# Token tiles of 384 rows, one PSUM bank per block of h, and a two-block program for an expert's last tile

**Trace summary.** One profiled execution on the slowest core, in us unless ns is written; L12 is line 12 of the kernel. 1 busy time (PEld: TensorE's weight loads), 2 busy tenths in 40 slices (PEclk: granted clock), 3 DMA queues, 4 the chain that ended last, 5 costly groups with the idle time before them and its releaser, 6 DMA issues.

```text
span 1463.0 us, 34393 instructions
## 1 busy us (share of the span) xinstructions
PE 1448.7 (99%) x11832; PEld 1291.9 (88%) x11832; DVE 978.5 (67%) x2493; ACT 780.0 (53%) x1547; POOL 265.8 (18%) x299
## 2 busy tenths in 40 slices
PE   9999999999999999999999999999999999999997
PEld 7889998889988999889999999998888888888886
DVE  7888878889888888888766666665333333333332
ACT  7677767677766777765444444444333333333332
POOL 1011111111111111112322222125112121211212
PEclk9999999999999999999999999999999999999998
DMA  5311030211321121032454443323111111111110
GB/s 122 102 53 45 30 102 29 67 32 43 107 70 33 33 83 35 31 103 74 145 193 137 136 134 125 107 98 129 46 42 56 47 59 43 44 52 38 57 45 26
DMA packets 59771, 108.02 MB, mean 74 GB/s; under 512 B 18807, under 2 KB 33666, under 8 KB 59644
## 3 DMA queue, kind: packets, MB, share of 16 engines
q1 hardware_dynamic: 41100, 47.46, 11.6%
q0 software_dynamic: 18544, 58.96, 11.5%
HBM read 75.61 MB, written 32.31 MB: 74 GB/s over the span
## 4 chain that ended last, share of the span: by engine, by line
PE 97%; DVE 1%; issue 1%; DMA 0%; ACT 0%; POOL 0%; POOLq 0%; ACTq 0%; DVEq 0%
PE pO L1585 34%; PE pS L1893 11%; PE pO L1901 10%; PE pS L1574 10%; PE pO L1841 9%; PE pS L1858 8%; PE pO L1903 5%; PE pM L1893 4%; PE pT L1884 1%; PE pO L1594 1%; PE pM L1657 1%; PE pT L1776 1%; PE pO L1758 0%; PE pO L1732 0%; PE pS L1745 0%
## 5 line engine op out<-in xcount | busy, mean ns | idle before, releaser
L741 ACT ACTIVATE R<-pS 128x512 f32<-128x512 f32 (+1 forms) x400 | 213.6, 589 | 169.6 <-PE pS L1574 169.6
L1585 PE MATMUL pO<-AH,VH 64*128 64x512 f32 (+1 forms) x1520 | 303.6, 382 | 0.0
L1585 PE MATMUL pO<-AL,VH 64*128 64x512 f32 (+1 forms) x1520 | 303.5, 382 | 0.0
L1585 PE MATMUL pO<-AH,VL 64*128 64x512 f32 (+1 forms) x1520 | 303.0, 381 | 0.0
L1184 DVE TENSOR_TENSOR AL<-A,AH 128x512 fp32r<-128x512 f32 (+1 forms) x400 | 272.1, 680 | 13.7
L1901 PE MATMUL pO<-VL,AH 128*128 128x512 f32 x640 | 229.5, 397 | 0.8 <-DVE AL L1482 0.8
L750 ACT ACTIVATE A<-R 128x512 f32<-128x512 f32 (+1 forms) x400 | 227.3, 626 | 0.0
L1182 DVE CAST AH<-A 128x512 fp32r<-128x512 f32 (+1 forms) x400 | 168.4, 421 | 40.8 <-ACT A L750 40.7
L1903 PE MATMUL pO<-VL,AL 128*128 128x256 f32 x640 | 179.3, 280 | 0.0
L1585 PEld LDWEIGHTS pO<-AH,VH 64*128 64x128 f32 x1520 | 152.9, 184 | 18.5 <-issue 0.3
L1585 PEld LDWEIGHTS pO<-AL,VH 64*128 64x128 f32 x1520 | 153.0, 184 | 17.9
(11 more groups left out here) (281 smaller groups left out, 2413.3 us busy)
## 6 DMA issues: line engine op xcount, KB each, us to landing
raw<-in_w_dram POOLq DMA_DIRECT2D x22, 1024.0 KB, 7.3
A<-token_rows SPq DMA_DIRECT2D x20, 536.0 KB, 3.5
uT<-in_u_dram SPq DMA_DIRECT2D x16, 512.0 KB, 3.7
xin<-token_rows SPq DMA_DIRECT2D x23, 268.0 KB, 3.0
A<-in_w2t_dram POOLq DMA_DIRECT2D x8, 512.0 KB, 5.5
raw<-in_z_dram SPq DMA_DIRECT2D x24, 128.0 KB, 3.7
raw<-in_v_dram SPq DMA_DIRECT2D x12, 256.0 KB, 4.4
raw<-in_v_dram SPq DMA_DIRECT2D x4, 768.0 KB, 5.1
```

What stands on the lines that cost most here:

```text
L741: s_.activation(R[k % 2][:, 0:n], pS[k % 2][:, 0:n], ACT.Relu, scale=1.0 / S).then_inc(relu_done, 1)
L1585: last = t_.matmul(pO[:, (KD * r + d) * QW:(KD * r + d) * QW + n], vv[rows, vo + k * D + d * P:vo + k * D + (d + 1) * P], a[k % NBUF][rows ...
```

**Old kernel.**

- median time: 1464.6 us
- span of the profiled execution: 1463.0 us
- times of the timed executions: 1464.6, 1464.75, 1463.97 us; the profiled one has no time beside its span
- PE busy: 1448.7 us, 99%
- DVE, ACT, POOL busy: 978.5, 780.0, 265.8 us
- chain that ended last: PE 97%
- granted TensorE clock in each stretch of 600 to 1100 us: 1.00
- first layer's tile loop: about 714 to 984 us, 22 tiles
- matmuls of layer 1 / layer 2 in that loop: 1056 / 1056
- idle time of the weight loads of layer 1 in the loop: 1.2 us in all

**Task.**

```python
# attention: B=4, S=2496, D=256, d_qk=64
attn = np.maximum((1 / S) * (z @ z.T), 0) ** 2
x = (u * (attn @ v)).reshape(9984, 256)

# first expert layer: E=8 experts, F=1024
do_compute = x @ w_skip > 0                 # only these rows are computed
xc = x[do_compute]
e_idx = np.argmax(xc @ w_gate, axis=1)
gate_w = softmax(xc @ w_gate)[chosen]
for e in range(E):
    h = np.maximum(xc[mask_e] @ w1[e], 0)
    y[mask_e] = gate_w[mask_e] * (h @ w2[e])
out = x; out[do_compute] = xc + y

# second expert layer, on all 9984 rows
logits = out @ w_gate2 + modality_bias[modality_id]
for e in range(E):
    out2[mask_e] = gate_w2[mask_e] * (np.maximum(out[mask_e] @ w1_2[e], 0) @ w2_2[e])
```

**Change tried.** The first layer's tile goes from 256 to 384 rows. Each of the eight blocks of h now has a PSUM bank for itself while it is made (four banks, used in the order 0, 2, 1, 3, twice), and eight `AH`/`AL` buffers instead of four. `XTH`/`XTL` are held once, not twice, and each half (kd) is transposed, copied and split alone. SyncE loads x twice: to `xin` for the transposes, and to `xrows` for the sums at the end; ScalarE's copy `keep_x` is gone. The number of tiles is ceil(blocks / 3), and `full_to` says, per expert, up to which tile TensorE runs the three-block program; behind that it runs one of two blocks. The other engines always work on three blocks. `xin` now lies over two `AH` buffers, and so its loads wait for the end of attention; the threshold of `early` is two tiles of the new size. The transposes of the second layer's first tile move from attention's end into the lead, and the scatter of the last chunk is issued ahead of a load.

```diff
-TT = 256
+TT = 384
+BANK = (0, 2, 1, 3)
+SHORT = 2
...
+        xin = AH_all[:, NF * QW:NF * QW + SUB * ROW].bitcast(F32).rearrange("p (s d) -> p s d", s=SUB)
...
+                    def load_x(t, row, keep=True):
+                        if ph == 0:
+                            rows = xs[ds(row, rows_in), :].rearrange("(s p) d -> p s d", p=P)
+                            sp.wait_ge(q.x_transposed, t + 1)
+                            sp.dma_start(xin, rows).then_inc(q.x_loaded, 16)
+                            if keep:
+                                par = sp.snap(t % 2, min_val=0, max_val=1)
+                                sp.wait_ge(q.y_out, t)
+                                sp.dma_start(tile_rows(par), rows).then_inc(q.x_kept, 16)
+                            return
...
                     more = sp.value_load(early[0:1, ph:ph + 1], min_val=0, max_val=1)
                     with sp.If(more > 0):
+                        if ph == 0:
+                            sp.wait_ge(pv_done, NBUF + KT * CHUNKS)
+                            sp.wait_ge(*stored_rows(CHUNKS - 1))
...
             row_meta(CHUNKS)
+            scatter_chunk(CHUNKS)
             wait(pv_done, NBUF + KT * CHUNKS)
             wait(PH[1].x_transposed, 2)
             load_w2t(1)
-            scatter_chunk(CHUNKS)
...
+                    f(v_.tensor_scalar(tiles_i[:, es], rows_by, float(P - 1), None, ALU.add))
+                    f(v_.tensor_scalar(tiles_i[:, es], tiles_i[:, es], P.bit_length() - 1, None, ALU.logical_shift_right))
+                    f(v_.tensor_copy(blocks_f[:, :], tiles_i[:, es]))
+                    f(v_.tensor_scalar(tiles_i[:, es], blocks_f[:, :], 43.0, 86.0, ALU.mult, ALU.add))
...
+            def layer1(h, f, n, second=None):
+
+                i, b = 0, BANK[f % QT]
                 for kd in range(KD):
+                    if kd and second is not None:
+                        second()
                     for w, x in ((w1h, XTH), (w1h, XTL), (w1l, XTH)):
...
+                        last = t_.matmul(pO[:, b * QW:b * QW + n], w[h][:, kd, f * P:(f + 1) * P], x[:, kd, 0:n],
+                                         start=(i == 0), stop=(i == 3 * KD - 1))
+                        i += 1
+                last.then_inc(PH[0].h_psum, 1)
+
+            def layer2(h, f, blocks, third=None):
+
+                for s in range(blocks):
+                    if s == 2 and third is not None:
+                        third()
+                    for m, (a, w) in enumerate(((AH, w2h), (AH, w2l), (AL, w2h))):
+                        last = t_.matmul(ybank[s][:, 0:YW], a[f][:, s * P:(s + 1) * P], w[h][:, f, 0:YW],
+                                         start=(f == 0 and m == 0), stop=(f == NF - 1 and m == 2), skip_group_check=True)
                 last.then_inc(PH[0].h_used, 1)
...
+            for f in range(NF):
+                pe.wait_ge(PH[0].h_split, 4 + f + 1)
+                layer2(0, f, SUB, (lambda: pe.wait_ge(base_ready, CHUNKS + 1)) if f == 0 else None)
+                if f == 4:
+                    pe.wait_ge(PH[1].xt_split, 2)
+                    transpose_in(1, 0)
+                if f == 6:
+                    transpose_in(1, 1)
+            gate_columns(1)
...
+                            pe.wait_ge(q.xt_split, 2 * t + 1)
+                            with pe.If(t < full):
+                                for f in range(NF):
+                                    product1(f, TT)
+                                for f in range(NF):
+                                    product2(f, SUB)
+                                    if f == 0:
+                                        prefix_x2(t, prefix_loop)
+                                    if f == 2:
+                                        transpose_in(t + 1, 0)
+                                    if f == 5:
+                                        transpose_in(t + 1, 1)
+                            with pe.Else():
+                                for f in range(NF):
+                                    product1(f, SHORT * P)
+                                for f in range(NF):
+                                    product2(f, SHORT)
+                                    if f == 3:
+                                        prefix_x2(t, prefix_loop)
+                                    if f == 4:
+                                        transpose_in(t + 1, 0)
+                                    if f == 6:
+                                        transpose_in(t + 1, 1)
```

More of the change, by code:

```diff
@@ L137, in bass_attention_two_moe @@
         gcols = sb("gcols", [P, 2 * P])
[L138 removed]
+        AH_all = sb("AH", [P, NBUF * QW], F32R)
+        AH = [AH_all[:, i * QW:(i + 1) * QW] for i in range(NBUF)]
+        xin = AH_all[:, NF * QW:NF * QW + SUB * ROW].bitcast(F32).rearrange("p (s d) -> p s d", s=SUB)
         AL = [sb(f"AL{i}", [P, QW], F32R) for i in range(NBUF)]
@@ L194, in bass_attention_two_moe @@
         tok_at2 = sb("tok_at2", [P, SUB2], U32)
[L195 to L200, removed]
+        chunk_rows = [xrows[:, i, :, :] for i in range(2)]
+        x2a = uT[:, :, :].rearrange("p k q -> p (k q)")[:, 0:SUB * ROW].rearrange("p (s d) -> p s d", s=SUB)
+        x2s = xT[:, :, :].rearrange("p k q -> p (k q)")[:, 0:SUB * ROW].rearrange("p (s d) -> p s d", s=SUB)
+        ybank = (pS[0], pS[1], pM)
         consts_loaded = sem("consts_loaded")
@@ L490, in _ @@
                             with sp.If(hi == total):
-                                load_x(total, within(e * CAP, 0, GR * CAP - rows_in))
+                                load_x(total, within(e * CAP, 0, GR * CAP - rows_in), keep=False)
                         if ph == 1 and at > 0:
@@ L897, in _ @@
                             h_high(3)
-                            take_x(t + 1, (t + 1) % 2)
-                            keep_x(t + 1, (t + 1) % 2)
+                            exp_tile(t)
+                            for f in range(4, NF):
+                                h_high(f)
                             with act.If(t == lo):
-                                ahead(range(WP))
+                                ahead(range(WP - 1))
+                                take_x(t + 1, 0, pT)
+                                ahead((WP - 1,))
+                                take_x(t + 1, 1, pT)
+                            with act.Else():
+                                take_x(t + 1, 0, pT)
+                                take_x(t + 1, 1, pT)
                     with act.Else():
@@ L1343, in finish_groups @@
                 v_.tensor_scalar(cum[:, ph, :], sums[:, :], 1.0, None, ALU.add)
+                if ph == 0:
+                    v_.scalar_tensor_tensor(out=full_to[:, :], in0=sums[:, 1:E + 1], scalar=1.0, in1=blocks_f[:, :], op0=ALU.add, op1=ALU.subtract)
                 v_.tensor_scalar(load_from[:, ph, :], sums[:, 0:E], early_f[:, ph:ph + 1], None, ALU.max)
@@ L1348, in _, with tile_sums @@
             finish_groups(0)
[L1349 to L1355, removed]
-                for s in (1, 0):
-                    row = xlead[:, s, :]
-                    v_.scalar_tensor_tensor(out=x2a[:, s, 0:D], in0=pS[s][:, 0:D], scalar=row[:, GATE:GATE + 1],
+            lead_low(4)
+            lead_low(5)
+            lead2_low(0)
+            lead_low(6)
+            lead_low(7)
+            lead2_low(1)
+            def tile_sums(rows):
+                q = PH[0]
+                for s in (1, 0, 2):
+                    row = rows(s)
+                    v_.scalar_tensor_tensor(out=x2a[:, s, 0:D], in0=ybank[s][:, 0:D], scalar=row[:, GATE:GATE + 1],
                                             in1=row[:, 0:D], op0=ALU.mult, op1=ALU.add)
-                    ins = v_.scalar_tensor_tensor(out=lg[:, s, 1, :], in0=pS[s][:, D:YW], scalar=row[:, GATE:GATE + 1],
+                    ins = v_.scalar_tensor_tensor(out=lg[:, s, 1, :], in0=ybank[s][:, D:YW], scalar=row[:, GATE:GATE + 1],
                                                   in1=row[:, LOGITS:LOGITS + E], op0=ALU.mult, op1=ALU.add)
@@ new lines, in _ @@
+                            for i in range(4):
+                                h_low(i)
+                            pick_expert(t)
+                            h_low(4)
+                            h_low(5)
+                            set_onehot(t)
+                            h_low(6)
+                            h_low(7)
+                            place_tile(t, prefix_loop)
+                            with dve.If(t == lo):
+                                next_low(turn_ + 1, 1 - at % 2, (0, 1))
+                                xt_low(t + 1, 0, pT)
+                                next_low(turn_ + 1, 1 - at % 2, (2,))
+                                xt_low(t + 1, 1, pT)
+                                next_low(turn_ + 1, 1 - at % 2, (3,))
@@ L1624, in sums @@
                     tail_sums(vo, n).then_inc(o_done, 1)
-                    if g == CHUNKS - 1:
-                        pe.wait_ge(PH[0].xt_split, 1)
```

(92 more changed lines are left out.)

279 lines of the change are left out of this document (142 added, 137 removed).

**Estimate beforehand.** TensorE was taken to bound the stage, never idle in the tile loop. Loop -20 us, lead tile +5, late x and small waits +5, net -10 us: 1454 us predicted, range 1442 to 1466.

**After the run.** New time over old: 1.0131, so slower.

The changed kernel takes 1483.8 us (median of 4 runs, 1481.8 to 1484.0) against 1464.4 us before: ratio 1.0131, 95% interval 1.0116 to 1.0145. It is 19.4 us slower.

What follows compares the result with a forecast made beforehand.

Steps and rivals of the forecast that it cites:

- the late x: First expert's tile 1: its x load waits for the last scatter, near 718 us; a stall of 4 to 5 us.
- 174 ns for a matmul of 384 columns: Loop body: cost put between 120 ns for 256 columns and 228 ns for 512.
- 11 full and 4 short: Loop: split of its 15 tiles, expecting four of seven large experts above 640 rows; 247 us against 267 before.
- the prediction's tile costs: Loop: a full new tile 17.95 us for three blocks, a short one about 12.45 us for two; before, 12.14 us.
- the third block: Lead tile: it grows by one block, 8.4 + 8.75 us against about 12.1, adding 5 us.
- 20 us off for seven tiles fewer: Loop: 22 tiles of 12.14 us, 267 us, become 15 tiles, 247 us, as fewer padded rows are computed.

Runs made afterwards that it cites:

- the last run: Changed kernel with w2 loaded early behind tile 1's x, GpSimd's subtractions behind the second layer's counts, and lead transposes moved later: 1464.0 us, ratio to before 0.9999.

**Why the prediction was wrong.**

The kernel takes 1483.8 us where 1454 (1442 to 1466) was predicted: 10 us faster was forecast, it is 19.4 us slower.

- **The main cause.** The time went into waits of TensorE at the loop's two ends, some with a stretch of half clock behind them, not into the loop. Two waits are the largest part of it. One is an 8.8 us wait for the third expert's transposed w2, whose load GpSimd issues only behind the scatter of the first expert's single loop tile. The other is a 5.5 us wait behind a VectorE instruction that stood for 8.03 us while GpSimd ran six subtractions. With both removed (the load issued once tile 1's x was in, the subtractions put behind the second layer's counts) the kernel took 1468.0 us, 15.8 us less. With three groups of transposes moved later in the lead tile as well it took 1464.0 us, level with before, at an unchanged loop body. So moving waits brought back the whole 19.4 us by which the kernel had become slower; it did not bring the 10 us that were forecast on top.
- **Where the forecast missed.** By stretch, in us (the forecast column is worked out from the prediction's terms; before, the tiles of 12.14 us; after, full ones of 17.95 and short ones of 12.45):

| stretch | forecast | measured |
|---|---|---|
| lead tile and rest of the first expert | +10 for the lead and the late x, -11.8 for one short tile instead of two old ones: -1.8 | +20.1 |
| experts two to eight | -8.0 | -7.2 |
| second layer | nothing | +8.5 |
| attention | nothing | -2.0 |

- **What a tile costs was right.** 174 ns for a matmul of 384 columns was predicted, 8.35 us for 48 is 174 ns; a full tile was put at 17.95 us and took 17.97 us.
- **The number of tiles was right, the split was not, and the loop's figure came out near by luck.** 15 loop tiles were predicted and ran. 11 full and 4 short were assumed; 9 and 6 ran, which is 11 us in the change's favour. With that split the prediction's tile costs give 19 us less for experts two to eight, and the time fell by 7.2 us only, from 250.5 to 243.3. 7.5 us of idle time, where there was none before, are most of the difference; the half clock in the second expert's first tile (10.52 us for its 48 products, 8.6 in the first tiles of the others) is another 1.9.
- **The lead was mis-sized.** It was put at 5 us for the third block and 4 to 5 us for a late x. It grew by 19.0 us, from 16.66 to 35.69. The x of tile 1 did come late, as said, but cost less (issued at 716.55 us, 2.18 us of waiting). Left out were 2.04 us for VectorE, which was making the tile counts when the second layer's transposes, newly in the lead, needed it; 4.83 us at the jump into the loop's second program; and the clock.
- **The step that failed: a tile loop taken as a closed sum.** The prediction took 20 us off for seven tiles fewer, added TensorE's work in the lead, and asked of the other engines only about x. It did not ask what else was hidden behind the tiles that were removed. Before, the first expert had two tiles behind the lead (25.5 us), and GpSimd's load of w2 after the first of them had 12.4 us to land (issued at 726.5, needed at 738.9 us). With one short tile left it was issued at 747.8 us, when TensorE had already come to need it, so the tile removed there gave nothing: that stretch took 26.6 us, 1.1 us more than before. Issuing this load ahead brought 6.4 us by itself, not the 11 to 12 expected; the x of tile 1 then landed 6.3 us after its issue instead of 3.3, and TensorE waited 6.37 us for it.
- **The second layer was not in the sum at all.** It became 8.5 us longer with no line of it retimed. Before, VectorE's conversion of the tile counts came while GpSimd was in the first of its subtractions, and it ended with that one, after 0.93 us; the next instruction ended with the second subtraction, after 1.34 us. After, one more scatter per tile held GpSimd back until its next piece was ready, it ran six subtractions in 7.4 us without a pause, and the conversion ended only with the last of them, after 8.03 us. With GpSimd behind the counts it took 0.17 us and the kernel 8.7 us less. So that GpSimd's subtractions held it is shown; why it was held for one of them before and for all six after, though by the trace it began 0.55 us ahead of the first, is not. The Trainium skill, "SBUF — State Buffer", section "SBUF: two separate sides", says that GpSimd and certain VectorE instructions take a shared port pair as an exclusive lock for a whole instruction and the other fully blocks; the 0.93 and 1.34 us of before agree with that, and a wait through six instructions goes beyond it.
- **Two programs in one loop.** TensorE's compare-and-branch in front of the short program took 3.46 us at its first use, 0.19 us in the median of 24. With the short program placed first the gap there fell from 4.83 to 1.47 us, but gaps of 4.0, 3.6 and 2.9 us appeared at other jumps and the kernel took 1491.0 us, 7.2 us more. The cost follows the placement of the code, so it is no wait for data. The likely reason is the loading of instructions: a 16 KB packet of the DMA queue that the profile calls "instruction" stands in the branch of 3.46 us, and in those of 4.12 and 2.97 us with the programs exchanged, and none in the first one there, which took 0.08 us. That the branch waited for this packet was not shown apart. The Trainium skill, "Runtime: NRT & Kernel Launch", section "Instruction fetch mechanics", says that a taken branch to a page that is not loaded forces a fetch before execution goes on; the 3.46 us and the packet would fit this.
- **The clock.** In the profiled execution each of these gaps was followed by work at the lower level: 0.50 granted at 712 to 714, 722 to 724, 732 to 734 and 752 to 760 us. The 48 matmuls after the longest one took 10.52 us instead of 8.6. In the lead and the rest of the first expert the mean granted clock was 0.90 and 0.76; before, it was 1.00 in both. A forecast that counts idle time alone misses this. But it does not come with every such gap: the first one, 2.04 us, stands in five other executions that were profiled, and it was followed by 0.50 in one of them and by 1.00 in four.

What stays open: with all those waits moved the kernel is level with before, not faster. From the start of the lead to the second expert it still takes 50.6 us (696.8 to 747.4 us; 42.2 in the kernel before), where the work alone comes to about 37 us (an estimate from the tile costs above: 8.4 + 8.75 + 0.9 us for the lead's tile, 4.5 us for routing and gates, 1 us for the transposes moved in, and 12.45 + 1.25 us). Gaps of 2.62, 5.97, 0.91 and 0.78 us make 10.3 us of the difference; the rest is put down to the lower clock (0.65 and 0.67 granted at 725 to 735 us). The 5.97 us stand at the branch into the short program; a version with one program only was not tried. Experts two to eight take 243.8 us there, 8.3 of them idle, where the tile costs alone come to about 231.5; which engine or queue sets these short waits was not tested either.

**What to carry to other kernels.**

When a change removes passes through a loop that TensorE never leaves, list what the other engines issue once per pass or once per group, and ask whether it still lands in time where a group shrinks to a single pass; the shortest group decides. A rate saved in the body is small change against one gap at an edge, and a gap of 2 us can cost some microseconds more in clock, in some executions and not in others. Look also past the loop: an engine that is delayed by one more scatter can turn a harmless overlap into a wait of several microseconds.

**What the runs showed of the hardware that was not expected.**

- A nine-column VectorE conversion to int32 took 8.03 us while GpSimd ran six subtractions of 1.25 us back to back, and 0.17 us when GpSimd stood behind it. In the kernel before it took 0.93 us and ended with the first of two back-to-back subtractions, so what decides how many it waits for is open.
- A compare-and-branch on TensorE's queue took 0.19 us in the median and 3.46 us at the first jump to a far program (4.12 us with the programs exchanged), with one 16 KB packet of the instruction queue inside each of the two.
- The granted clock read 0.50 after TensorE had stood still for as little as 2.04 us, in two of the six profiled executions that have this gap; in the other four it stayed at 1.00, and so it did after a gap of 2.62 us in the last run.
- Issuing 1 MB more of weights 4 us ahead of a load of 402 KB moved the latter's landing from 3.3 to 6.3 us after its issue, and TensorE's wait for it from 2.18 to 6.37 us.
